# Router threshold search: digits spread with the weight of their lowest bit, next levels from digit and base in one step

## The diff under test

The diagonal matrix of the spreading matmul is replaced for levels 1 to 5 by one whose diagonal is 2^shift, so that the digit arrives already shifted to its place. These matrices, 6 of 8 columns in a tile of 512 bytes for each partition, are written by six VectorE instructions in `threshold_table`. The levels of digits 2 to 5 are made as (table OR digit) XOR base in one instruction, with base kept in the form that the XOR needs; base takes up the digit by a later instruction, after the tests are written. At level 0 base, flip and to_float all start from the digit, and the clearing of base is gone. The last update of base is gone too: `members` combines base and digit itself.

```diff
@@ experts
+    weighed = kept("weighed", [P, 32, E], BF16)
@@ threshold_table
         dve.memset(pref[:, NT:, :], 0.0).then_inc(act_set, 1)
+        for n, shift in enumerate(SHIFTS):
+            dve.tensor_scalar(weighed[:, n, :], ident_bf[:, 0:E], 1.0 if n == 0 else float(2 ** shift), None, ALU.mult).then_inc(act_set, 1)
         dve.wait_ge(tabled, NPASS + 2)
-        dve.wait_ge(act_set, 3)
+        dve.wait_ge(act_set, 3 + NPASS)
@@ choose_all
-            if half == 1:
-                link(r, dve.memset(base[:, :], 0))
@@ thresholds
-            if n > 0:
+            if n == 1:
                 link(r, dve.tensor_scalar(levels, thr_tab[:, n, LEVELS[n]], base[:, 0:1], to_float[:, 0:1], ALU.bitwise_or,
+                                          ALU.bitwise_xor))
+            elif n > 1:
+                link(r, dve.tensor_scalar(levels, thr_tab[:, n, LEVELS[n]], digit_of(r)[:, 0:1], base[:, 0:1], ALU.bitwise_or,
                                           ALU.bitwise_xor))
             for half in halves:
                 ts = slice(half * NT // 2, (half + 1) * NT // 2)
                 dve.tensor_tensor(above[:, ts, LEVELS[n]], best[:, ts].unsqueeze(2).to_broadcast([P, NT // 2, w]),
                                   levels.bitcast(F32).unsqueeze(1).to_broadcast([P, NT // 2, w]),
                                   ALU.is_ge).then_inc(above_ready, 1)
+            if n > 0:
+
+                link(r, dve.tensor_tensor(base[:, :], base[:, :], to_float[:, :] if n == 1 else digit_of(r), ALU.bitwise_xor))
+
+        def digit_of(r):
+
+            return psOut[1][:, 0:1].bitcast(I32) if isinstance(r, int) and r == 0 else digit[:, 0:1]
@@ descend
-            found = psOut[1][:, 0:1].bitcast(I32) if isinstance(r, int) and r == 0 else digit[:, :]
+            found = digit_of(r)
             if n == NPASS - 1:
                 link(r, dve.tensor_reduce(most[:, :], psR[:, SPREAD:SPREAD + E], AX.X, ALU.max))
                 link(r, dve.tensor_scalar(found, most[:, :], -1.0, None, ALU.add))
-            else:
-                link(r, dve.tensor_reduce(found, psR[:, SPREAD:SPREAD + E], AX.X, ALU.max))
-            link(r, dve.scalar_tensor_tensor(base[:, :], found, SHIFTS[n], base[:, :], ALU.logical_shift_left,
-                                             ALU.bitwise_or))
+                return
+            link(r, dve.tensor_reduce(found, psR[:, SPREAD:SPREAD + E], AX.X, ALU.max))
             if n == 0:
-
-                link(r, dve.tensor_scalar(flip[:, 0:1], base[:, :], 31, -1, ALU.arith_shift_right, ALU.bitwise_xor))
-                link(r, dve.tensor_scalar(to_float[:, :], flip[:, 0:1], -2 ** 31, None, ALU.bitwise_or))
+                step(dve.tensor_scalar(base[:, :], found, SHIFTS[n], None, ALU.logical_shift_left))
+                link(r, dve.tensor_scalar(flip[:, 0:1], found, SHIFTS[n], 31, ALU.logical_shift_left, ALU.arith_shift_right))
+                link(r, dve.tensor_scalar(to_float[:, :], flip[:, 0:1], -1, -2 ** 31, ALU.bitwise_xor, ALU.bitwise_or))
@@ members
-            step(dve.tensor_tensor(theta[:, 0:1], base[:, :], to_float[:, :], ALU.bitwise_xor))
+            step(dve.tensor_tensor(theta[:, 0:1], base[:, :], digit_of(r), ALU.bitwise_xor))
@@ vector
-        link(0, dve.memset(base[:, :], 0))
@@ spread
-            pe.matmul(psR[:, SPREAD:SPREAD + E], n_full[:, 0:1].to_broadcast([P, P]), ident_bf[:, 0:E], start=True,
+            pe.matmul(psR[:, SPREAD:SPREAD + E], n_full[:, 0:1].to_broadcast([P, P]), weighed[:, n, :], start=True,
```

## What the kernel has to compute

```python
def _moe_ref(x, w_gate, w1, w2) -> np.ndarray:
    N, D = x.shape                      # 3072, 320
    E = w_gate.shape[1]                 # 8
    cap = N // E
    logits = x @ w_gate
    flat = logits.flatten()
    order = np.argsort(-flat)
    assigned = -np.ones(N, dtype=np.int64)
    counts = np.zeros(E, dtype=np.int64)
    for idx in order:
        tok, e = (int(idx) // E, int(idx) % E)
        if assigned[tok] >= 0 or counts[e] >= cap:
            continue
        assigned[tok] = e
        counts[e] += 1
        if (assigned >= 0).all():
            break
    out = np.zeros((N, D), dtype=np.float32)
    for e in range(E):
        mask = assigned == e
        h = np.maximum(x[mask] @ w1[e], 0.0)
        out[mask] = h @ w2[e]
    return out.astype(np.float32)

def _moe2_ref(x, w_gate, w_val, w_out) -> np.ndarray:
    gate = 1.0 / (1.0 + np.exp(-(x @ w_gate)))
    val = x @ w_val
    return (gate * val @ w_out).astype(np.float32)

# reference: x = attention output as [N, D]; x = _moe_ref(x); return _moe2_ref(x)
```

## Where the time went without the edit

| | us |
|---|---|
| median of 3 runs (lowest, highest) | 855.42 (853.74, 855.82) |
| profiled execution, own time | 854.44 |
| its span in the trace | 852.7 |
| TensorE busy (share of the span) | 805.2 (94%) |
| VectorE busy | 544.6 (64%) |
| 0 to 178.7 us (attention): TensorE busy, granted clock | 165.80, 0.99 |
| 178.7 to 197.3 us (first search): TensorE busy, granted clock | 7.63, 0.50 |
| 304 to 384 us (one expert): TensorE busy, granted clock | 78.86, 1.00 |

### Its profile

The page is one execution under the profiler, slowest core; times in us unless marked ns, Lnnn a source line. Parts: engine busy times, 40 slices in busy tenths (PEclk is TensorE's granted clock), DMA queues, the critical chain, the costliest instruction groups (busy, mean ns, idle before and its releaser), DMA issues.

```text
span 852.7 us, 17707 instructions
## 1 busy us (share of the span) xinstructions
PE 805.2 (94%) x6511; PEld 765.3 (90%) x6511; DVE 544.6 (64%) x1412; ACT 293.9 (34%) x554; POOL 129.4 (15%) x154
## 2 busy tenths in 40 slices
PE   6999999945999999999999999999999999999995
PEld 4899999832889989998999899989999999999995
DVE  7888798868767557646764676567556643653221
ACT  5455545422324321431243134213321432342221
POOL 3423433333001010210021010102010210101001
PEclk9999999955999999999999999999999999999998
DMA  7788877244213101300130032003101300320000
GB/s 135 154 174 163 177 160 158 67 126 124 63 32 101 32 25 51 115 16 8 49 114 23 0 92 71 23 19 106 38 23 49 104 18 16 102 63 24 1 1 23
DMA packets 126883, 60.54 MB, mean 71 GB/s; under 512 B 106544, under 2 KB 120112, under 8 KB 126832
## 3 DMA queue, kind: packets, MB, share of 16 engines
q1 hardware_dynamic: 124144, 51.21, 24.9%
q0 software_dynamic: 2688, 8.65, 2.8%
HBM read 50.80 MB, written 9.04 MB: 70 GB/s over the span
## 4 chain that ended last, share of the span: by engine, by line
PE 83%; DVE 8%; issue 1%; ACT 1%; DMA 1%; POOL 1%; DVEq 0%; ACTq 0%; SPq 0%; POOLq 0%
PE ps L1357 41%; PE psOut L1421 14%; PE ps L1398 8%; PE psR L1316 4%; PE psI L491 3%; PE psS L480 2%; PE psT L462 2%; PE psJ L497 2%; PE psX L522 2%; PE psE L472 1%; DVE shared L922 1%; PE psX L516 1%; PE psR L1345 1%; PE psU L507 1%; DVE prob L284 1%
## 5 line engine op out<-in xcount | busy, mean ns | idle before, releaser
L1357 PE MATMUL ps<-x_hi,Wgv 128*128 128x384 f32 x960 | 280.7, 342 | 0.7 <-DVE x_lo L1061 0.7
L1357 PE MATMUL ps<-x_lo,Wgv 128*128 128x384 f32 x576 | 193.8, 336 | 0.0
L1357 PEld LDWEIGHTS ps<-x_hi,Wgv 128*128 128x128 f32 x960 | 176.6, 188 | 1.3 <-DVE x_lo L1061 1.3
L1421 PE MATMUL psOut<-Wo,h_hi 128*128 128x320 f32 x564 | 125.1, 308 | 0.0
L1212 ACT ACTIVATE h_hi<-ps 128x384 fp32r<-128x384 f32 x96 | 47.2, 491 | 184.3 <-DVE ps L1068 184.3
L1357 PEld LDWEIGHTS ps<-x_lo,Wgv 128*128 128x128 f32 x576 | 108.3, 188 | 0.0
L1421 PEld LDWEIGHTS psOut<-Wo,h_hi 128*128 128x128 f32 x564 | 96.9, 188 | 0.0
L1398 PE MATMUL ps<-h_hi,W 128*128 128x384 f32 x320 | 93.9, 346 | 0.0
L1421 PE MATMUL psOut<-Wo,h_lo 128*128 128x320 f32 x282 | 87.1, 309 | 0.0
L1357 PE MATMUL ps<-x_hi,W 128*128 128x384 f32 x315 | 86.6, 339 | 0.0
L1068 DVE TENSOR_TENSOR ps<-results,ps 128x384 f32<-128x384 f32 x96 | 53.8, 560 | 49.6 <-PE ps L1357 46.9
(11 more groups left out here) (212 smaller groups left out, 1310.4 us busy)
## 6 DMA issues: line engine op xcount, KB each, us to landing
raw<-in_moe_w_dram SPq DMA_DIRECT2D x15, 512.0 KB, 4.4
raw<-in_moe_w_dram SPq DMA_DIRECT2D x16, 480.0 KB, 3.7
raw<-in_moe_w_dram SPq DMA_DIRECT2D x16, 256.0 KB, 3.8
q_raw<-in_q_dram SPq DMA_DIRECT2D x24, 160.0 KB, 2.7
k_raw<-in_k_dram SPq DMA_DIRECT2D x24, 160.0 KB, 3.2
v_aug<-in_v_dram SPq DMA_DIRECT2D x24, 160.0 KB, 3.4
o_raw<-in_o_gate_dram SPq DMA_DIRECT2D x24, 160.0 KB, 3.5
x_dram<-x_sb SPq DMA_DIRECT2D x24, 160.0 KB, 2.2
```

The source lines that it names most:

```text
L1357: ins = pe.matmul(out_ap, parts(w, cols), x[:, a, :], start=(k == 0), stop=(k == len(passes) - 1))
L1421: ins = pe.matmul(psOut[t][:, 0:DM], x[:, PS + s, cols], Wo[:, f, w, :], start=(f == 0 and n == 0), stop=(f == M2 - 1 and n == 2))
```

## Expected

TensorE was taken to bound the kernel, except in the unhidden first search, where it waits in the exchange with VectorE. Terms: -1.1 - 1.2 - 0.5 + 0.4 = -2.4 us, so 853.0 us, range 851.3 to 855.2 us.

## Measured

Change in run time: -0.41%.

| | before | with the change |
|---|---|---|
| median of 11 runs (lowest, highest), us | 855.42 (853.49, 856.5) | 852.19 (850.48, 853.86) |
| ratio to before, 95% interval | | 0.9959 (0.995 to 0.9969) |
| profiled execution's span, us | 852.7 | 849.0 |

The change makes the kernel 0.41% faster (0.31 to 0.50%). Here are the lines of the trace after that answer to the rows shown of before.

What follows compares the result with a forecast made beforehand.

Steps and rivals of the forecast that it cites:

- the first search: Router's first threshold search, unhidden: 0.20 us off levels 1 to 4 and the last, 0.10 off level 0; 1.1 us.
- the six routings: Searches beside experts: 6 x 0.20 = 1.2 us at one awaited count, 0.5 us at the last level's count.
- the cost of 0.4 us for the setup: Attention stage: six added small VectorE multiplies, 8 wide, stand in the chain and delay everything by 0.4 us.
- The step: Threshold search, between a digit's reduction and the next levels: the linked update of base takes 0.20 us.
- The scalar now read from PSUM: Levels of the first threshold search: a scalar read from PSUM, named as a possible cost but given no size.
- The strongest way to slower: Attention stage: setup makes VectorE and GpSimd operations collide; with slower PSUM scalars, 856.5 us; chance of slower 0.07.

## Afterwards

### Why the prediction was right, and where its terms were off

**The main cause of the outcome.** The change makes the kernel 0.41% faster (852.19 us from 855.42) mainly because one linked VectorE instruction, the update of base, left the way from a digit to the next comparisons, where TensorE waits for it. With that instruction put back on the chain in the six routings beside experts alone the kernel took 854.22 us (ratio to before 0.9982, 0.997 to 0.9994), so 2.0 of the 3.2 us came back. Put back in all routings it took 854.60 us (0.999, 0.998 to 1.0), but in its trace about 0.67 us of the loss is one instruction that met GpSimd where it was put. The forecast was 853.0 us (851.3 to 855.2) with the same mechanism, and the time lies in that range, on the forecast side of before. Three terms had the wrong size, though, and their errors partly cancelled: by the traces the first search gave about 0.5 us less than forecast and the six routings 1.3 us more, and the cost of 0.4 us for the setup did not show. That the total came within 0.8 us is in part luck. The largest chance, 0.50, stood on a change within 0.3%; it was 0.41%.

**The step is worth 0.20 us on the chain: right.** Before, reduction, update and levels of one level of the first search started at 185.40, 185.60 and 185.80 us; after, reduction and levels at 185.28 and 185.49. The scalar now read from PSUM, left unpriced, adds 0.01 us.

**The first search, where nothing hides the chain, gives back 1.1 us (0.20 us at five places and 0.10 at level 0): mis-sized.** The trace shows 0.62 us for the search, and 0.56 with `members`, the instructions that pick the expert's tokens right behind it. The term left out the other end of the move. Behind the comparisons the update is waited for, and so VectorE has two waits ahead of the instruction that reads the count; the one for the count then stands in the queue by itself. From the end of the count to its read it took 0.11 us instead of 0.03, at five levels, so that a level gave back 0.10 us rather than 0.20; five times about 0.09 us is most of the 0.48 us that are missing. The last level, where the update is gone altogether, gave the 0.20 us that it was put at (0.19 from the start of its last digit to the start of `members`). With the update only counted and not waited for, the gap went back to 0.02 us and four levels took 10.63 us instead of 10.97. The kernel took 851.45 us (0.9948 of before, 0.9928 to 0.9968), which is not told apart from the change's time, and in its trace the 0.42 us won in the search were gone again by the end of the sixth routing beside an expert. That the update would run where VectorE otherwise idles, as the forecast had it, was true of the instruction, and not of its wait.

**The six routings beside experts give back 1.7 us: mis-sized.** The trace shows 2.97 us. The reasoning was that TensorE waits once in each of these routings, ahead of the count of level 3, and that the whole step of 0.20 us shows there: it does, with a wait of 0.60 us instead of the 0.81 us with the update on the chain. For the last level only 0.08 us was taken of a count that ran 0.93 instead of 0.77 us; it now runs 0.78 us, so the full 0.15 us was to be had. The step put back costs 0.43 us in a period from expert to expert (80.13 instead of 79.70 us), where the prediction had 0.28 (0.20 and 0.08); 0.35 us of it are these two rows, and the rest is not traced to a row.

**What neither was in the prediction nor in the change's design.** With the update on the chain the period is 80.13 us, and before it was 80.18. So the other parts of the change, above all the last update that is gone, show nothing in that period that is clear of the setup: the kernel before with only the unread setup added (the tile of weights and its six multiplies) has 80.11 us, and in its trace a wait that VectorE's sequencer handles stands earlier by one place, which makes the way from a count to the next VectorE instruction 0.25 instead of 0.33 us. Also, in the first pass of the loop over experts, TensorE had waited 1.13 us before, against 0.86 in the later passes, and this surplus of 0.27 us is absent in all five kernels that have the setup (0.60 to 0.61 us in the first pass as in the later ones, or 0.80 to 0.82 with the update on the chain). Over the five periods the setup alone took 0.68 us off in its trace (400.42 us instead of 401.10), so about 0.7 of the 2.97 us are not the update's. The times of whole runs can't show this: that kernel's ratio was 1.0002 (0.9992 to 1.0013). The setup comes ahead of these instructions in VectorE's program; by what it shifts them was not tried and stays open.

**The setup costs 0.4 us, delaying everything behind it: mis-sized.** The six multiplies took 0.96 us, partly because the first met GpSimd (0.61 us, the others 0.16), and the delay did not pass on whole. The kernel before with the setup alone took 855.35 us (1.0002, 0.9992 to 1.0013), which by itself excludes neither 0 nor 0.4 us. One tile further on the traces show where most of it went: the chain behind it had waited on a collision before. VectorE's and GpSimd's timelines of the kernel before:

```profile
38.82 1.99 DVE L315 SCALAR_TENSOR_TENSOR gate<-tanh_o,rden 128x320 f32<-128x320 f32 x1
```

```profile
38.64 1.82 POOL L783 TENSOR_TENSOR Wgv<-raw,Wgv 128x768 fp32r<-128x768 f32 x1 [3.25 <-ACT Wgv L769]
```

The instruction of 0.49 us at most other tiles takes 1.99 us while GpSimd's is under way. With the setup alone it starts at 40.11 us, past GpSimd's work, and takes 0.49 us; an earlier one, den, took 0.64 instead of 0.17. The matmuls that need the tile (transposes of x_sb) start at 41.88 us with the setup alone, and at 41.87 without. Counted from the start of the six instructions that stand first in `threshold_table`, these matmuls come 8.85 us later before the change, and 8.94 with the setup alone and with the change: at that tile the setup costs 0.09 us. The strongest way to slower, collisions that cost more than the search gives, did not come. What the setup costs at the end of the attention stays open. Over the six kernels whose attention differs at most by the setup it ended anywhere from 176.86 to 178.63 us (177.16 with the change, 177.25 before), and much of that spread stood there ahead of the setup already, as `threshold_table` began anywhere from 32.94 to 34.19 us.

The Trainium skill, "SBUF — State Buffer", Terms, says that VectorE and GpSimd arbitrate for a shared port pair that is held for a whole instruction, and that "the loser fully blocks". By that rule, a stretched VectorE instruction should not end ahead of GpSimd's, and the traces agree: in the first search of the kernel with the update on the chain, one of 0.16 us took 0.83 and ended at 183.64, GpSimd's at 183.63, and the one of 1.99 us above ended at 40.81, GpSimd's at 40.46. Not every VectorE instruction is stretched: before the change the update of base at 181.22 us, which reads one of its two inputs from PSUM, took its 0.16 us while a GpSimd tensor_tensor was under way.

### What to carry to other kernels

To price a step taken off a latency chain, follow it to its new place too: where it stands directly ahead of an instruction that others wait for, its semaphore wait comes onto the path even if its work does not. An update that nobody reads before the next wait need only be counted (0.09 us a level in the first search here, though the trace of the whole kernel did not end up shorter by it). An engine that is 94% busy can still stand at one place of each pass behind another engine's chain; the waits listed by line show it, and a cut there counts in full, once per pass (0.20 us of wait here, with the update off the chain).

### What the runs showed of the hardware that was not expected

- With two semaphore waits ahead of one VectorE instruction it took 0.11 us from the end of the count to its start, against 0.02 to 0.03 us where one was left.
- A VectorE instruction of one element per partition took 0.83 us instead of 0.16 while a GpSimd tensor_tensor ran, and ended with it; one that read an input from PSUM kept its 0.16 us.
- With an unread tile and six VectorE instructions added, which ran more than 200 us ahead, a sequencer's wait in a loop stood one place earlier and each pass was about 0.07 us shorter. By what they do this stays open.
